# Token mixing in two passes over the last 64 rows of x: high and low halves stacked in one full tile

## The chip, the cores and the metric

The kernel runs on one core of one Trainium2 chip. The metric is the device time of one execution in microseconds (us), given as the median of several runs. Beside it stands one execution that the hardware profiler recorded; its span runs from the first to the last instruction.

## What is computed

Three layers follow each other, on batches of B = 4 sequences with S = 576 positions and 512 channels (8 heads of 64): causal attention with a cumulative bias, a gated feed-forward layer ("RWKV" channel mixing), and a mixer. Only the mixer bears on this case:

```
xt = x.transpose(0, 2, 1)
h  = maximum(xt @ w_tok1, 0) @ w_tok2        # token mixing: over the 576 positions, width 256
u  = x + h.transpose(0, 2, 1)
h2 = maximum(u @ w_ch1, 0) @ w_ch2           # channel mixing, width 1536
out = u + h2
```

All is float32. Products are made in float32r from split operands: a value is rounded to a high half (`hi`), and the low half (`lo`) is what the rounding left. A product of two values is then hi x hi + hi x lo + lo x hi, three passes of TensorE for one; lo x lo is left out.

## The kernel before, in words

Each engine has its own instruction stream, written out by hand in `rwkv_mixer_kernel` and ordered by slot tables; semaphores carry the order between engines. Attention and the gated layer share the first part of the kernel (slots 0 to `LAST_SLOT`). The mixer's first steps for batch 0 lie in the last turn of that part (`START_SLOTS`); the rest is a loop over batches whose order `mixer_order` gives: channel products (`ch`) of one batch, and between them, one at a time, the steps `x`, `tok`, `u` of the next batch and `out` of this one. The last batch is written out behind the loop.

The first product of the token mixing contracts over S = 576 rows: `NBLK` = 5 tiles, four of 128 rows and one of `REST` = 64 rows. The steps of one batch that the change touches:

- `x` (five times a batch): TensorE transposes a tile of `x_t` into a PSUM bank (line 836). ScalarE rounds it to the high half `xs[0][:, n]` (L1039). VectorE subtracts that from the bank, which gives the low half `xs[1][:, n]` (L1267), and adds to `a_free`. For the last tile all of this is on 64 partitions.
- `tok` (twice a batch, `TT` = 2 output tiles of 128 of the 256 columns of `w_tok1`): TensorE forms `bank[128, 512]` in 5 x 3 passes of 512 columns. `products` (L167 to L177) issues them; all its matmuls carry line 175. `rows_of=rows` (L843) cuts the last tile to 64 rows. For the first output tile a wait on `a_free` stands ahead of each row tile's passes. ScalarE's `h_hi` (L1042) and VectorE's `h_lo` (L1271) read the bank.
- `u`: the second product, by `w_tok2`; VectorE adds x (L1253).

Around a `tok` step in the loop stand channel products of 288 columns (`u_hi,c_hi` and so on), in the first batch value products of the gated layer (`k_hi,wv_hi`).

The weights `w_tok1` come in by two transfers that SP issues at L487 and L489, behind those of `w_ch1` and ahead of the stores of the gated layer's next to last step (`store_gated`, L466). ScalarE splits them in slot `W1_SLOT` of the last turn once `w1_in` reaches 32 (L1070 to L1072, recorded at L1033), VectorE forms the low halves (L1311, L1312, recorded at L1245), and TensorE waits for `w1_lo` = 2. In the trace all operands with names like w1 and w2, or c1 and c2, appear without their numbers (`w_hi`, `c_hi`). `w_ch2` is loaded once the gated products are done (L507), and GpSimd (POOL) splits it into `c_hi` and `c_lo` (L670, L673).

The functions, with the profile's line numbers:

Of the kernel before, what the change touches and what calls it, by code (L numbers as in the profile page):

```python
# [7 lines left out]
F32 = mybir.dt.float32  # L8
# [4 lines left out]
P = 128  # L13
B, HEADS, S, D = 4, 8, 576, 64
DM = HEADS * D
# [6 lines left out]
NBLK = -(-S // P)  # L22
REST = S - (NBLK - 1) * P
# [140 lines left out]
    return P if i < NBLK - 1 else REST  # L164


def products(nc, out, w, x, w_cols, x_cols, tiles, first=True, last=True, rows_of=None, wait=None):  # L167


    for n, (tw, tx) in enumerate(tiles):  # L170
        if wait is not None:
            wait(n)
        r = P if rows_of is None else rows_of(tw)
        for m, (a, b) in enumerate(((0, 0), (0, 1), (1, 0))):
            done = nc.tensor.matmul(out, w[a][0:r, tw, w_cols], x[b][0:r, tx, x_cols],  # L175
                                    start=first and n == 0 and m == 0, stop=last and n == len(tiles) - 1 and m == 2)
    return done  # L177


def same(tiles):  # L180
    return [(t, t) for t in tiles]
# [56 lines left out]
def rwkv_mixer_kernel(nc, q, k, v, s, mu_k, mu_r, w_k, w_v, w_r, w_tok1, w_tok2, w_ch1, w_ch2, out):  # L238
    with ExitStack() as ctx:
# [79 lines left out]
        w1, w1_raw = hi_lo("att", 1, "w1", [P, NBLK, DT])  # L319
# [3 lines left out]
        xs, _ = hi_lo("wrk", 1, "xs", [P, NBLK, DM])  # L323
# [42 lines left out]
        w1_in, w2_in, c1_in = sem("w1_in"), sem("w2_in"), sem("c1_in")  # L366
# [52 lines left out]
        def _(sp):  # L419
# [64 lines left out]
            for c in range(CT):  # L484
                sp.dma_start(c1_raw[:, c, :], c1_v[c, :, :]).then_inc(c1_in, 16)
            full = (NBLK - 1) * P
            sp.dma_start(w1_raw[:, 0:NBLK - 1, :],  # L487
                         w_tok1[0:full, :].rearrange("(c p) n -> p c n", p=P)).then_inc(w1_in, 16)
            sp.dma_start(w1_raw[0:REST, NBLK - 1, :], w_tok1[full:S, :]).then_inc(w1_in, 16)  # L489
            store_gated(STEPS - 2)  # L490
            sp.wait_ge(xm_lo, reach(STEPS - 1, 2 * CT, 2 * CT))
            sp.dma_start(w2_raw[:], w_tok2.rearrange("(c p) n -> p c n", p=P)).then_inc(w2_in, 16)
# [185 lines left out]
        def _(pe):  # L678
# [139 lines left out]
            def token(b, base, shift, kind, hf, n, nth):  # L818

                order = [e[:2] + e[3:] for e in mixer_order(True)] if shift else \  # L820
                    [(k, 1, m, u) for u, (k, _, m) in enumerate(START)]
                xs_split = {m: u + 1 for k, _, m, u in order if k == "x"}
                bank = t_bank[(nth + shift) % 2]

                if shift == 0 and nth < 2:
                    pe.wait_ge(t_free[nth], T_TOTAL[nth])
                elif nth == 0:
                    pe.wait_ge(a_free, base)
                else:
                    pe.wait_ge(a_free, base + (nth - 1))  # L830
                if kind == "x":
                    if n == 0:
                        pe.wait_ge(x_in, (b + 1) * 32)
                    pe.sem_inc(passed["pe"], 1)
                    for c in range(CT):
                        done = nc.tensor.transpose(bank[0:rows(n), c * P:(c + 1) * P],  # L836
                                                   x_t[:, c, n * P:n * P + rows(n)], ident[:])
                if kind == "tok":
                    if n == 0:
                        pe.wait_ge(w1_lo, 2)  # L840

                    done = products(nc, bank, w1, xs, slice(n * P, (n + 1) * P), slice(0, DM),
                                    same(range(NBLK)), rows_of=rows,  # L843
                                    wait=lambda t: pe.wait_ge(a_free, base + xs_split[t]) if n == 0 else None)
                if kind == "u":
                    if n == 0:
                        pe.wait_ge(w2_lo, 1)

                    done = products(nc, bank[:, 0:HALF], h1, w2, slice(n * P, (n + 1) * P),
                                    slice(hf * HALF, (hf + 1) * HALF), same(range(TT)),  # L850
                                    wait=lambda t: pe.wait_ge(a_free, base + nth - (TT - 1 - t))
                                    if n == 0 and hf == 0 else None)
                if kind == "out":
                    pe.wait_ge(y_added, reach(b * 2 + hf, CT, CT))
                    for c in range(CT):
                        done = nc.tensor.transpose(bank[0:TR, c * P:(c + 1) * P],  # L856
                                                   u_t[:, c, hf * HALF + n * TR:hf * HALF + (n + 1) * TR], ident[:])
                done.then_inc(a_filled, 1)
# [67 lines left out]
        def _(act):  # L926
# [104 lines left out]
            def split(loaded, n, raw, hi, done):  # L1031
                act.wait_ge(loaded, n)
                nc.scalar.activation(hi, raw, ACT.Copy).then_inc(done, 1)  # L1033
# [26 lines left out]
            for last in range(2):  # L1060
                step = STEPS - 2 + last
                for u in range(TURN_SLOTS):
                    gated(step, u)
                    mixes(GATE_AT + step * TURN_SLOTS + u)
                    if (last, u) in C1_SLOTS:
                        n = C1_SLOTS[last, u]
                        c, cols = n // 2, slice(n % 2 * DC // 2, (n % 2 + 1) * DC // 2)
                        split(c1_in, CT * 16, c1_raw[:, c, cols], c1[0][:, c, cols], c1_hi)
                    if last and u == W1_SLOT:
                        full = NBLK - 1  # L1070
                        split(w1_in, 32, w1_raw[:, 0:full, :], w1[0][:, 0:full, :], w1_hi)
                        split(w1_in, 32, w1_raw[0:REST, full, :], w1[0][0:REST, full, :], w1_hi)  # L1072
                    if last and u == W2_SLOT:
                        split(w2_in, 16, w2_raw[:], w2[0][:], w2_hi)
                    if last:
                        for _ in START_SLOTS.get(u, []):
                            start(next(uses))
# [19 lines left out]
        def _(dve):  # L1097
# [145 lines left out]
            def split(hi_done, n, raw, hi, lo, done):  # L1243
                dve.wait_ge(hi_done, n)
                nc.vector.tensor_tensor(lo, raw, hi.bitcast(F32), ALU.subtract).then_inc(done, 1)  # L1245
# [16 lines left out]
            def token(b, base, shift, kind, hf, n, nth):  # L1262
                bank = t_bank[(nth + shift) % 2]
                if kind == "x":
                    r = rows(n)
                    dve.wait_ge(xs_hi, b * NBLK + n + 1)
                    nc.vector.tensor_tensor(xs[1][0:r, n, :], bank[0:r, :], xs[0][0:r, n, :].bitcast(F32),  # L1267
                                            ALU.subtract).then_inc(a_free, 1)
                if kind == "tok":
                    dve.wait_ge(h1_hi, b * TT + n + 1)  # L1270
                    nc.vector.scalar_tensor_tensor(h1[1][:, n, :], bank, 0.0, h1[0][:, n, :].bitcast(F32),  # L1271
                                                   ALU.max, ALU.subtract).then_inc(a_free, 1)
                if kind == "u":
                    u_sum(bank, base + nth, hf, n)
                    u_low(b * 2 + hf, base + nth, hf, n)
                if kind == "out":
                    o = hf * 3 + n
                    dve.wait_ge(a_filled, base + nth + 1)
                    dve.wait_ge(out_stored[o % 2], (b * 3 + o // 2 + 1) * 16)
                    nc.vector.tensor_copy(o_sb[:, o % 2, :], bank[0:TR, :]).then_inc(a_free, 1)  # L1280
# [19 lines left out]
            for last in range(2):  # L1300
                step = STEPS - 2 + last
                for u in range(TURN_SLOTS):
                    gated(step, u, LAST_RECIPROCALS)
                    mixes(GATE_AT + step * TURN_SLOTS + u)
                    if (last, u) in C1_SLOTS:
                        n = C1_SLOTS[last, u]
                        c, cols = n // 2, slice(n % 2 * DC // 2, (n % 2 + 1) * DC // 2)
                        split(c1_hi, n + 1, c1_raw[:, c, cols], c1[0][:, c, cols], c1[1][:, c, cols], c1_lo)
                    if last and u == W1_SLOT:
                        full = NBLK - 1  # L1310
                        split(w1_hi, 1, w1_raw[:, 0:full, :], w1[0][:, 0:full, :], w1[1][:, 0:full, :], w1_lo)  # L1311
                        split(w1_hi, 2, w1_raw[0:REST, full, :], w1[0][0:REST, full, :], w1[1][0:REST, full, :],  # L1312
                              w1_lo)
                    if last and u == W2_SLOT:
                        split(w2_hi, 1, w2_raw[:], w2[0][:], w2[1][:], w2_lo)
                    if last:
                        for _ in START_SLOTS.get(u, []):
                            start(next(uses))
# [43 lines left out]
```

## Time and profile before

| | us |
|---|---|
| median of 3 runs | 945.97 |
| the 3 runs | 947.44, 945.97, 943.14 |
| profiled execution | 944.42 |
| its span | 942.6 |
| TensorE busy (PE), of the span | 889.1 (94%) |
| VectorE busy (DVE) | 518.8 (55%) |
| ScalarE busy (ACT) | 385.1 (41%) |
| GpSimd busy (POOL) | 397.0 (42%) |

The span is 1.8 us shorter than the time of the same execution; what lies outside it is start and end. In the rows PE is TensorE's matmuls, PEld its weight loads, which overlap them, and SPq the queue on which SP issues transfers. A row `psum<-xs_hi,w_hi 64*128 64x512` is a matmul with weights of 64 rows by 128 columns (here the x tile's or the weight tile's named operand) that streams 64 partitions by 512 columns. The durations of neighbouring matmuls overlap; the distance of their starts tells what one of them takes of the engine. "idle before" and an arrow name what the engine waited for.

### The profile page before, as it was taken

To read this page: it belongs to the slowest core of one execution; us is meant where nothing else is said; L and a number is where in the kernel's file an instruction comes from. 1 tells how busy PE (TensorE), PEld (TensorE's weight loads), DVE (VectorE), ACT (ScalarE), POOL (GpSimd) and SP (SyncE) were. 2 spreads that over 40 slices of the span, in tenths; PEclk is the share of its full clock that TensorE was granted. 3 is DMA by queue.
4 is the path that set the end of the run, shared out by engine and by line. 5 is a ranking of instruction groups with operands and counts; after the bars stand their busy time and mean duration, and the time that the engine had idled before them with its cause. 6 is when DMAs were issued, how large, how long until landed. Compare 5 with 4: busy or idle time off the path is not lost.

```text
span 942.6 us, 18975 instructions
## 1 busy us (share of the span) xinstructions
PE 889.1 (94%) x6693; PEld 827.3 (88%) x6693; DVE 518.8 (55%) x1228; ACT 385.1 (41%) x985; POOL 397.0 (42%) x684
## 2 busy tenths in 40 slices
PE   5886689999999999999999999999999999999997
PEld 4665578898889988988899989999999999999996
DVE  3666767878878788687866643322323232323222
ACT  2565566566665666655634521211121112111110
POOL 4575986867777678676647418000000000000000
PEclk9997999999999999999999999999999999999999
DMA  4661212041221312202041231100010001000000
GB/s 105 198 168 39 63 40 58 27 96 39 77 64 32 96 39 63 78 27 77 2 167 43 67 108 64 51 26 1 25 50 25 0 25 50 25 0 26 1 26 26
DMA packets 79981, 51.62 MB, mean 55 GB/s; under 512 B 60320, under 2 KB 69088, under 8 KB 79904
## 3 DMA queue, kind: packets, MB, share of 16 engines
q1 hardware_dynamic: 79904, 50.63, 18.8%
q8 instruction: 44, 0.72, 0.3%
q14 instruction: 33, 0.27, 0.1%
HBM read 41.10 MB, written 9.51 MB: 54 GB/s over the span
## 4 chain that ended last, share of the span: by engine, by line
PE 73%; issue 8%; POOL 7%; DVE 6%; ACT 3%; DMA 1%; SPq 1%; DVEq 0%; POOLq 0%; ACTq 0%
PE psum L175 55%; PE psum L762 6%; PE psum L718 4%; PE psum L733 3%; POOL sq L643 2%; ACT z L946 2%; DVE z L1133 2%; POOL v_hl L566 1%; PE psum L699 1%; DVE p_t L1151 1%; POOL z L580 1%; PE psum L856 1%; POOL k_lo L647 1%; PE psum L743 1%; PE psum L836 1%
## 5 line engine op out<-in xcount | busy, mean ns | idle before, releaser
L175 PE MATMUL psum<-u_hi,c_hi 128*128 128x288 f32 x384 | 116.2, 302 | 0.9 <-DVE u_lo L1259 0.8
L1284 DVE SCALAR_TENSOR_TENSOR hid_lo<-psum,hid_hi 128x288 fp32r<-128x288 f32 x96 | 43.9, 458 | 130.8 <-ACT hid_hi L1052 130.8
L1052 ACT ACTIVATE hid_hi<-psum 128x288 fp32r<-128x288 f32 x96 | 39.5, 412 | 182.7 <-PE psum L175 182.7
L175 PE MATMUL psum<-hid_hi,c_hi 128*128 128x288 f32 x384 | 113.9, 297 | 0.0
L175 PE MATMUL psum<-hid_hi,c_lo 128*128 128x288 f32 x384 | 113.3, 295 | 0.0
L175 PE MATMUL psum<-u_hi,c_lo 128*128 128x288 f32 x384 | 113.1, 295 | 0.0
L175 PE MATMUL psum<-hid_lo,c_hi 128*128 128x288 f32 x384 | 113.1, 295 | 0.0
L175 PE MATMUL psum<-u_lo,c_hi 128*128 128x288 f32 x384 | 113.0, 294 | 0.0
L580 POOL TENSOR_SCALAR z<-cum_k,cum_qp 128x128 f32<-128x128 f32 (+4 forms) x160 | 91.9, 583 | 49.3 <-DMA cum_k<-cum_scratch 35.1
L946 ACT ACTIVATE z<-z,z_min 128x128 f32<-128x128 f32 (+4 forms) x160 | 95.1, 596 | 36.4 <-DVE z_min L1133 36.1
L1133 DVE CUSTOM_DVE_ANT_0 z<-psum,z 128x128 f32<-128x128 f32 (+4 forms) x160 | 70.5, 478 | 24.3 <-PE psum L718 18.4
L175 PE MATMUL psum<-k_hi,wv_hi 128*128 128x288 f32 x256 | 80.1, 313 | 0.0
L175 PE MATMUL psum<-xm_hi,wk_hi 128*128 128x288 f32 x256 | 79.2, 309 | 0.0
L1151 DVE TENSOR_TENSOR p_t<-psum,p_t 128x512 fp32r<-128x512 f32 (+2 forms) x112 | 66.2, 609 | 23.3 <-ACT p_t L959 20.3
L718 PE MATMUL psum<-k_t,q_t 64*64 64x288 f32 (+4 forms) x576 | 66.6, 343 | 11.4 <-DVE z_min L1133 11.2
L643 POOL TENSOR_TENSOR sq<-rel 128x288 f32<-128x288 f32 x64 | 43.5, 680 | 77.0 <-ACT k_hi L1014 76.7
L175 PE MATMUL psum<-k_lo,wv_hi 128*128 128x288 f32 x256 | 75.5, 295 | 0.0
L175 PE MATMUL psum<-xm_lo,wk_hi 128*128 128x288 f32 x256 | 75.5, 295 | 0.0
L175 PE MATMUL psum<-k_hi,wv_lo 128*128 128x288 f32 x256 | 75.5, 295 | 0.0
L175 PE MATMUL psum<-xm_hi,wk_lo 128*128 128x288 f32 x256 | 75.2, 294 | 0.0
L175 PEld LDWEIGHTS psum<-u_hi,c_hi 128*128 128x128 f32 x384 | 72.1, 188 | 3.5 <-issue 2.1
L733 PE MATMUL psum<-ident,z 128*128 128x128 f32 (+2 forms) x480 | 61.7, 269 | 13.2 <-issue 11.9
(121 smaller groups left out, 2337.9 us busy)
## 6 DMA issues: line engine op xcount, KB each, us to landing
cum_k<-cum_scratch SPq DMA_DIRECT2D x32, 288.0 KB, 3.7
q_raw<-in_q SPq DMA_DIRECT2D x32, 144.0 KB, 2.6
k_raw<-in_k SPq DMA_DIRECT2D x32, 144.0 KB, 2.8
mixed_scratch<-gate SPq DMA_DIRECT2D x32, 144.0 KB, 1.8
x_t<-mixed_scratch SPq DMA_DIRECT2D x8, 576.0 KB, 4.4
out<-o_sb SPq DMA_DIRECT2D x24, 192.0 KB, 2.1
v_raw<-in_v SPq DMA_DIRECT2D x32, 128.0 KB, 2.4
c_raw<-in_moe_w_ch SPq DMA_DIRECT2D x4, 768.0 KB, 6.5
```

The source lines that it names most:

```text
L175: done = nc.tensor.matmul(out, w[a][0:r, tw, w_cols], x[b][0:r, tx, x_cols], start=first and n == 0 and m == 0, stop=last and n == len(til ...
L566: done = nc.gpsimd.tensor_tensor(v_hl[0:r, blocks, h, 1 - h, :], v_raw[0:r, blocks, h, :], v_hl[0:r, blocks, h, h, :].bitcast(F32), ALU.su ...
L580: done = nc.gpsimd.tensor_scalar(z_view(h, i), cum_k[0:r, h, 0:n], -1.0, cum_qp[0:r, i, h:h + 1], ALU.mult, ALU.add)
L643: nc.gpsimd.tensor_tensor(sq[:, f % 2, :], rel[:, f % 2, :], rel[:, f % 2, :], ALU.mult).then_inc(sq_ready, 1)
L718: done = nc.tensor.matmul(s_bank[h][0:SIZE[i], at:at + c1 - c0], q_t[hp, a, AT[i]:AT[i + 1]], k_t[hp, b, c0:c1], start=m == 0, stop=m == 2)
L733: done = nc.tensor.transpose(t_bank[bank][0:SIZE[k], n * r:(n + 1) * r], keys, ident[0:r, 0:r])
L762: done = nc.tensor.matmul(o_bank[h][:, q0:PART_W[part]], v_hl[:, b, h, :, :].rearrange("p l d -> p (l d)"), x, start=b == 0 and hl == 0, s ...
L946: nc.scalar.activation(w, w, ACT.Exp, bias=z_min[0:SIZE[i], h, i:i + 1], scale=-1.0, accum_out=z_sum[0:SIZE[i], p % 2, i, h:h + 1]).then_i ...
L1052: nc.scalar.activation(hid[0][:, f % 3, :], s_bank[f % 2][:, 0:HALF], ACT.Relu).then_inc(hid_hi, 1)
L1133: nc.vector.tensor_tensor_reduce(out=cols, in0=s_bank[h][0:r, at:at + n], in1=cols, scale=1.0, scalar=z_min[0:r, h, NBLK:NBLK + 1] if c0 e ...
L1151: nc.vector.tensor_tensor(lo, src, hi.bitcast(F32), ALU.subtract).then_inc(t_free[bank], 1)
L1284: nc.vector.scalar_tensor_tensor(hid[1][:, f % 3, :], s_bank[f % 2][:, 0:HALF], 0.0, hid[0][:, f % 3, :].bitcast(F32), ALU.max, ALU.subtra ...
```

## The change

The last 64 rows of x no longer stand as a high tile and a low tile of 64 rows each. The high half stays on partitions 0 to 63 of `xs[0]`'s last tile; VectorE writes the low half to partitions 64 to 127 of the same tile. The last 64 rows of `w_tok1` are loaded twice, to partitions 0 to 63 and 64 to 127, and split into `w1[0]` and `w1[1]` over all 128. Two passes over 128 rows then do the last tile: the first is w_hi x (x_hi, x_lo), the second w_lo x (x_hi, x_lo), which holds a product lo x lo that was left out before. `products` loses the argument `rows_of`, and the waits ahead of the tiles stay in place. SP issues one transfer more, and ScalarE waits for `w1_in` = 48.

```diff
--- before.py
+++ after.py
@@ -164,15 +164,14 @@
     return P if i < NBLK - 1 else REST
 
 
-def products(nc, out, w, x, w_cols, x_cols, tiles, first=True, last=True, rows_of=None, wait=None):
+def products(nc, out, w, x, w_cols, x_cols, tiles, first=True, last=True, wait=None):
 
 
     for n, (tw, tx) in enumerate(tiles):
         if wait is not None:
             wait(n)
-        r = P if rows_of is None else rows_of(tw)
         for m, (a, b) in enumerate(((0, 0), (0, 1), (1, 0))):
-            done = nc.tensor.matmul(out, w[a][0:r, tw, w_cols], x[b][0:r, tx, x_cols],
+            done = nc.tensor.matmul(out, w[a][:, tw, w_cols], x[b][:, tx, x_cols],
                                     start=first and n == 0 and m == 0, stop=last and n == len(tiles) - 1 and m == 2)
     return done
 
@@ -486,7 +485,8 @@
             full = (NBLK - 1) * P
             sp.dma_start(w1_raw[:, 0:NBLK - 1, :],
                          w_tok1[0:full, :].rearrange("(c p) n -> p c n", p=P)).then_inc(w1_in, 16)
-            sp.dma_start(w1_raw[0:REST, NBLK - 1, :], w_tok1[full:S, :]).then_inc(w1_in, 16)
+            for r in (0, REST):
+                sp.dma_start(w1_raw[r:r + REST, NBLK - 1, :], w_tok1[full:S, :]).then_inc(w1_in, 16)
             store_gated(STEPS - 2)
             sp.wait_ge(xm_lo, reach(STEPS - 1, 2 * CT, 2 * CT))
             sp.dma_start(w2_raw[:], w_tok2.rearrange("(c p) n -> p c n", p=P)).then_inc(w2_in, 16)
@@ -839,9 +839,14 @@
                     if n == 0:
                         pe.wait_ge(w1_lo, 2)
 
-                    done = products(nc, bank, w1, xs, slice(n * P, (n + 1) * P), slice(0, DM),
-                                    same(range(NBLK)), rows_of=rows,
-                                    wait=lambda t: pe.wait_ge(a_free, base + xs_split[t]) if n == 0 else None)
+                    full = NBLK - 1
+                    products(nc, bank, w1, xs, slice(n * P, (n + 1) * P), slice(0, DM), same(range(full)), last=False,
+                             wait=lambda t: pe.wait_ge(a_free, base + xs_split[t]) if n == 0 else None)
+                    if n == 0:
+                        pe.wait_ge(a_free, base + xs_split[full])
+                    for part in range(2):
+                        done = nc.tensor.matmul(bank, w1[part][:, full, n * P:(n + 1) * P], xs[0][:, full, :],
+                                                start=False, stop=part == 1)
                 if kind == "u":
                     if n == 0:
                         pe.wait_ge(w2_lo, 1)
@@ -1068,8 +1073,8 @@
                         split(c1_in, CT * 16, c1_raw[:, c, cols], c1[0][:, c, cols], c1_hi)
                     if last and u == W1_SLOT:
                         full = NBLK - 1
-                        split(w1_in, 32, w1_raw[:, 0:full, :], w1[0][:, 0:full, :], w1_hi)
-                        split(w1_in, 32, w1_raw[0:REST, full, :], w1[0][0:REST, full, :], w1_hi)
+                        split(w1_in, 48, w1_raw[:, 0:full, :], w1[0][:, 0:full, :], w1_hi)
+                        split(w1_in, 48, w1_raw[:, full, :], w1[0][:, full, :], w1_hi)
                     if last and u == W2_SLOT:
                         split(w2_in, 16, w2_raw[:], w2[0][:], w2_hi)
                     if last:
@@ -1264,7 +1269,8 @@
                 if kind == "x":
                     r = rows(n)
                     dve.wait_ge(xs_hi, b * NBLK + n + 1)
-                    nc.vector.tensor_tensor(xs[1][0:r, n, :], bank[0:r, :], xs[0][0:r, n, :].bitcast(F32),
+                    low = xs[1][:, n, :] if r == P else xs[0][r:2 * r, n, :]
+                    nc.vector.tensor_tensor(low, bank[0:r, :], xs[0][0:r, n, :].bitcast(F32),
                                             ALU.subtract).then_inc(a_free, 1)
                 if kind == "tok":
                     dve.wait_ge(h1_hi, b * TT + n + 1)
@@ -1309,8 +1315,7 @@
                     if last and u == W1_SLOT:
                         full = NBLK - 1
                         split(w1_hi, 1, w1_raw[:, 0:full, :], w1[0][:, 0:full, :], w1[1][:, 0:full, :], w1_lo)
-                        split(w1_hi, 2, w1_raw[0:REST, full, :], w1[0][0:REST, full, :], w1[1][0:REST, full, :],
-                              w1_lo)
+                        split(w1_hi, 2, w1_raw[:, full, :], w1[0][:, full, :], w1[1][:, full, :], w1_lo)
                     if last and u == W2_SLOT:
                         split(w2_hi, 1, w2_raw[:], w2[0][:], w2[1][:], w2_lo)
                     if last:
```

## Rows read from the trace of the kernel before

**Rows 1.** The page: busy time with share and instructions; granted TensorE clock in 40 slices.

```profile
PE 889.1 (94%) x6693; PEld 827.3 (88%) x6693; DVE 518.8 (55%) x1228; ACT 385.1 (41%) x985; POOL 397.0 (42%) x684
...
PEclk9997999999999999999999999999999999999999
```

**Rows 2.** Table of stretches: busy us of each engine, granted clock, DMA share, GB/s.

```profile
565.00:660.00 95.00, 94.08 (x685) 91.19 (x684) 30.04 (x58) 18.42 (x41) 20.70 (x21) 1.00 0.11 37
660.00:756.00 96.00, 95.93 (x704) 93.27 (x703) 29.82 (x61) 17.64 (x39) 0.00 (x0) 1.00 0.08 25
...
852.00:942.60 90.60, 83.78 (x634) 82.82 (x632) 24.80 (x53) 11.67 (x28) 0.00 (x0) 0.98 0.07 21
```

**Rows 3.** What TensorE waited for, 480 us to the end: total us, times, longest.

```profile
PE psum L856 <- DVE u_t L1334: 1.7, 1, 1.7
...
PE psum L175 <- DVE h_lo L1271: 0.8, 1, 0.8
```

**Rows 4.** TensorE's timeline in the loop: start us, duration us, line, operation.

```profile
627.24 0.39 PE L175 MATMUL psum<-xs_hi,w_hi 128*128 128x512 f32 x1
...
629.78 0.39 PE L175 MATMUL psum<-xs_hi,w_lo 128*128 128x512 f32 x1
630.10 0.50 PE L175 MATMUL psum<-xs_hi,w_hi 64*128 64x512 f32 x1
630.44 0.39 PE L175 MATMUL psum<-xs_lo,w_hi 64*128 64x512 f32 x1
630.67 0.39 PE L175 MATMUL psum<-xs_hi,w_lo 64*128 64x512 f32 x1
630.99 0.40 PE L175 MATMUL psum<-u_hi,c_hi 128*128 128x288 f32 x1
631.22 0.29 PE L175 MATMUL psum<-u_lo,c_hi 128*128 128x288 f32 x1
...
631.49 0.29 PE L175 MATMUL psum<-u_hi,c_hi 128*128 128x288 f32 x1
...
634.14 0.29 PE L175 MATMUL psum<-hid_hi,c_lo 128*128 128x288 f32 x1
634.27 0.39 PE L175 MATMUL psum<-xs_hi,w_hi 128*128 128x512 f32 x1
```

**Rows 5.** Timeline of TensorE's weight loads, first batch, first output tile.

```profile
554.24 0.18 PEld L175 LDWEIGHTS psum<-xs_hi,w_hi 64*128 64x128 f32 x1 [0.37 <-issue]
...
555.14 0.19 PEld L175 LDWEIGHTS psum<-k_hi,wv_hi 128*128 128x128 f32 x1 [0.37 <-issue]
```

**Rows 6.** TensorE's groups by form, 560 us on: busy us, mean ns of one.

```profile
L175 PE MATMUL psum<-xs_hi,w_hi 64*128 64x512 f32 x7 | 3.5, 499 | 0.0
```

**Rows 7.** TensorE's timeline, first batch, first output tile.

```profile
553.92 0.40 PE L175 MATMUL psum<-xs_hi,w_lo 128*128 128x512 f32 x1
...
555.38 0.30 PE L175 MATMUL psum<-k_lo,wv_hi 128*128 128x288 f32 x1
```

**Rows 8.** VectorE's timeline: the last tile's subtraction (first batch); a successor in the loop.

```profile
552.18 0.68 DVE L1267 TENSOR_TENSOR xs_lo<-psum,xs_hi 64x512 fp32r<-64x512 f32 x1 [1.35 <-ACT xs_hi L1039]
...
613.74 0.46 DVE L1284 SCALAR_TENSOR_TENSOR hid_lo<-psum,hid_hi 128x288 fp32r<-128x288 f32 x1 [0.35 <-ACT hid_hi L1052]
```

**Rows 9.** Timelines of SP's transfers and of ScalarE's split of w_tok1.

```profile
487.62 0.57 SPq L489 DMA_DIRECT2D w_raw<-in_moe_w_tok  x1
509.21 0.35 SPq L466 DMA_DIRECT2D mixed_scratch<-gate  x1
...
521.77 1.35 ACT L1033 ACTIVATE w_hi<-w_raw 128x1024 fp32r<-128x1024 f32 x2
523.52 0.41 ACT L1005 ACTIVATE gate<-psum 128x288 f32<-128x288 f32 x1 [0.40 <-PE psum L175]
```

**Rows 10.** GpSimd's timeline; line 175 by operand: ns min/median/max, first and last start.

```profile
562.84 1.29 POOL L673 TENSOR_TENSOR c_lo<-c_raw,c_hi 128x512 fp32r<-128x512 f32 x1
...
L175 PE MATMUL psum<-hid_hi,c_hi x384: 290/295/382, 571.2 to 933.6; 128*128 128x288 f32 x192
```

## The prediction

> **What bounds the kernel now.** I read the page first, for which engine sets the time and at which clock: TensorE (PE) is busy 94% of the span, and the row of the granted clock shows full speed after the opening [rows 1]. The change touches work from 487 us on, so I next read the table of stretches. From 565 us to the end TensorE runs with hardly a gap: 94.08 of 95.00 us, 95.93 of 96.00 us in each of the next two stretches (one of them is shown), all at a granted clock of 1.00, the 2.4 GHz level; only the stretch with the end of the kernel falls to 83.78 of 90.60 us [rows 2]. VectorE is busy for less than a third there. Then I read what TensorE waited for from 480 us on. The list is short, and the longest items are one wait of 1.7 us on an addition into u_t at the very end and one of 0.8 us on h_lo [rows 3]. So behind the token mixing's first product, time that TensorE saves is saved from the end: every other engine follows it, and no transfer or queue sets its pace.
>
> Last I read the timeline of TensorE pass by pass, because only starts tell what a pass costs: the duration of a pass (0.39 us) overlaps that of the next. In the loop's first batch, the twelve passes of one token tile over 128 rows start from 627.24 to 629.78 us, so one costs (629.78 - 627.24) / 11 = 0.231 us. Then come the three passes over 64 rows, and the spacing is no longer even: 0.32 us from the last full pass to the first short one, then 0.34, 0.23, then 0.32 to the next group, whose first pass over 288 columns takes 0.23 us instead of the 0.135 us that such a pass takes (631.22 to 631.49 us is two of them) [rows 4]. The step down to 64 rows costs (0.32 - 0.231) + (0.34 - 0.231) = 0.20 us, and the step back up (0.32 - 0.231) + (0.23 - 0.135) = 0.18 us. The short passes are thus no cheaper than full ones, and they bring 0.38 us of their own. The weight load shows how: the first load over 64 rows starts only with its matmul, after 0.37 us in which no weights were loaded, and so does the first load over 128 rows behind the block [rows 5]; elsewhere a load is under way while the pass before it streams. It is not the wait on the semaphore ahead of the last tile: only the first of the two output tiles has that wait, while the mean of all seven recorded first short passes from 560 us on, of both output tiles, is as long as this one, 499 ns [rows 6].
>
> **The passes.** From the start of the last full pass to the start of the second pass of the next group is 631.22 - 629.78 = 1.44 us in the loop [rows 4] and 555.38 - 553.92 = 1.46 us for the first batch [rows 7]. There are two such blocks a batch, eight in all: two in the first batch (551 to 561 us) and six in the loop. After the change the same stretch holds three full passes (the last of the earlier tiles, and two of the merged tile) and one of 288 columns: 3 x 0.231 + 0.135 = 0.83 us. The gain is 0.63 us x 2 + 0.61 us x 6 = **4.9 us**. Of it 8 x 0.231 = 1.8 us is the pass removed, and 3.1 us the two steps of shape. The trace has no such merged tile; the nearest row for its passes is the full pass of the same 512 columns, 0.231 us, and I take that. Upper bound: they keep the whole 0.38 us of the steps, which leaves 1.8 us of gain. Lower bound: nothing in the rows makes a 512-column pass shorter than 0.23 us.
>
> Two rules of the Trainium skill differ here. "TensorE: Matmul & The Clock Gate", section on LDWEIGHTS, says that a weight load's time goes with its columns and that its row count does not matter; taken alone, it makes the steps none of the rows' business, and the sum would be the 1.8 us of the removed passes. "TensorEngine Tiling (Array Packing)", under the key properties of its tiling modes, says that a change of tiling mode drains the engine; by that rule the sum stays 4.9 us, and the trace agrees with a stall at each of the two steps.
>
> **The low half of the last 64 rows.** VectorE's subtraction keeps its shape, 64x512, and now writes partitions 64 to 127 from inputs on 0 to 63. The row of before is 0.68 us from 552.18 us [rows 8]. No VectorE row crosses halves, so I bound it between 0.68 us and twice that; I take 0.68. In the first batch it ends at 552.86 us and its reader now comes at 553.92 + 0.23 = 554.15 us, a cover of 1.3 us, wider than the 0.68 us of the upper bound. In the loop the instruction queued behind it, a hid_lo, starts at 613.74 us after 0.35 us of idle time [rows 8], 16 us ahead of its readers at 630.10 us [rows 4]. The idle time would hide half of a doubling; the other half would have to hold TensorE through the ring of three hid tiles. Cost: 0, at worst 0.3 us a batch, 1 us in all.
>
> **The extra load of w_tok1's last rows.** SP issues one more transfer of 64 KB; the present one takes 0.57 us of its queue at 487.62 us, and the next transfer behind it, which waits for gate, is issued at 509.21 us [rows 9]. So 21 us of waiting cover it. Without that cover it would put 0.57 us into the store of gate, on which a chain to TensorE hangs. ScalarE's split, which now waits for three transfers instead of two, starts at 521.77 us [rows 9], over 30 us after the issue. Splitting 128 rows by 256 columns instead of 64 by 256 costs nothing by the rows of ScalarE: 64 more partitions work side by side, and 0.40 us idle stands behind the pair of splits [rows 9]. Lower bound 0, upper bound 0.1 us.
>
> **What is late next.** TensorE reaches the first product with c2 about 1.2 us earlier. Its first c_lo starts at 562.84 us and takes 1.29 us, so it is ready at 564.1 us, against a need at 571.2 us [rows 10]; the load is itself released by TensorE and comes 0.6 us earlier. The 0.8 us on h_lo [rows 3] follows the end of the second output tile and stays as long as it is. The additions and the transfers of the tail follow TensorE too. None gives back any of the gain.
>
> **Sum.** The profiled execution took 944.42 us, with a span of 942.6 us. Less 4.9 us that is 939.5 us. The median of the three runs, 945.97 us, lies 1.55 us above it, so on the median's scale the forecast is **941.0 us**, which is 0.52% less. The three runs lie between 943.14 and 947.44 us, so a measurement of this kernel can tell about 0.5% (4.7 us) from no change. The forecast stands nearly on that line.
>
> **Rivals.**
> (a) Only the pass goes; the stalls stay. They would come from something else about the last tile (where it lies, or the turn from one group to the next), and the merged tile would show them too. For it: the trace shows no tile of 128 rows in this place. Against: where a block begins, TensorE goes from one group of products to another and from 288 to 512 columns without a gap (634.14 to 634.27 us [rows 4], a plain 0.13 us), and the stall comes once at each change of row count and nowhere inside the block. Time: 945.97 - 1.8 = 944.1 us. Chance 0.12. The LDWEIGHTS rule of the Trainium skill named above would give this number.
> (b) The subtraction across halves runs twice as long and is no longer covered in the loop: up to 1 us given back, 942.0 us. Chance 0.08.
> (c) Slower: TensorE's granted clock falls in the loop. The merged passes put data on all 128 rows where 64 idled. The place is 565 to 852 us, now at 1.00 [rows 2]; the opening, where the clock row has 7 and 9 [rows 1], shows that it can fall in this kernel. At the 1.2 GHz level each microsecond of full-speed work takes one more, so the gain is used up when 4.9 us of work fall to it, and the kernel is slower by over 0.5% from 9.6 us of work on; a stretch of 12 us gives 945.97 - 4.9 + 12 = 953 us. Against: 12 of every 15 passes of the same tile already use all rows, at 1.00. Chance 0.03.
>
> **How the numbers follow.** Forecast as worked out 0.77, (a) 0.12, (b) 0.08, (c) 0.03. The forecast's own spread is about 0.3 us by the readings and 1 to 1.5 us by the runs. The range reaches from 939.0 up to (a), 944.3 us, which leaves out (c) and the ends of the spread. Faster by over 0.5% is a true gain of over 4.7 us: somewhat over half of the main case (0.45 of 0.77), and little of the others (0.05): 0.5. Slower is (c): 0.03. The rest, 0.47, is within 0.5%.
>
> **What would show it.** On TensorE's timeline: per output tile, fourteen passes at an even 0.23 us, no 64-row pass, no weight load that starts together with its matmul behind the twelfth pass, and 0.83 us where 1.44 us stood. A spacing over 0.3 us there means (a). VectorE's 64x512 subtraction at 0.68 us; over 1 us points to (b). The stretches 565 to 852 us at a clock of 1.00; less is (c). The same 0.8 us wait on h_lo, some 1 us earlier on the clock. The forecast is wrong if TensorE shows new idle time in the loop, or if the start of the loop, rather than its length, has moved.

## The result, and the profile after

| | before | after |
|---|---|---|
| median | 944.92 us (9 runs, 941.93 to 947.44) | 940.63 us (9 runs, 936.12 to 943.14) |
| profiled execution, span | 944.42, 942.6 us | 942.80, 940.9 us |

The ratio of the runs is 0.9951, with a 95% interval of 0.9929 to 0.9972. The changed kernel is faster, by 4.3 us in the medians; 941.0 us was forecast from a median of three, 945.97 us. Whether the gain is more or less than 0.5% the interval can't tell. In a later comparison the same two kernels had a ratio of 0.9967 (0.9942 to 0.9992). So both intervals lie below 1 and say "faster", and the size of each part has to come from the traces.

The page of the changed kernel, the parts that answer to [rows 1]:

```profile
PE 884.8 (94%) x6685; PEld 826.9 (88%) x6685; DVE 523.5 (56%) x1228; ACT 385.6 (41%) x985; POOL 398.5 (42%) x684
...
PEclk9997799999999999999999999999999999999998
```

TensorE has 8 matmuls less, one for each output tile, and is busy 4.3 us less. The table of stretches answers to [rows 2]:

```profile
565.00:660.00 95.00, 94.02 (x689) 92.03 (x689) 31.92 (x61) 19.17 (x43) 22.42 (x23) 1.00 0.13 43
660.00:756.00 96.00, 95.93 (x711) 94.41 (x710) 30.38 (x63) 17.66 (x39) 0.00 (x0) 1.00 0.08 25
...
852.00:940.90 88.90, 82.53 (x622) 81.60 (x620) 23.50 (x49) 11.27 (x27) 0.00 (x0) 0.97 0.07 21
```

The loop is as full as before and still at a granted clock of 1.00, the 2.4 GHz level; 96 us now hold 711 matmuls where they held 704. TensorE's timeline in the loop's first batch, the place of [rows 4] (start us, duration us):

```profile
628.98 0.39 PE L174 MATMUL psum<-xs_hi,w_hi 128*128 128x512 f32 x1
...
631.53 0.40 PE L174 MATMUL psum<-xs_hi,w_lo 128*128 128x512 f32 x1
631.76 0.40 PE L848 MATMUL psum<-xs_hi,w_hi 128*128 128x512 f32 x1
632.00 0.40 PE L848 MATMUL psum<-xs_hi,w_lo 128*128 128x512 f32 x1
632.23 0.29 PE L174 MATMUL psum<-u_hi,c_hi 128*128 128x288 f32 x1
632.37 0.30 PE L174 MATMUL psum<-u_lo,c_hi 128*128 128x288 f32 x1
```

The two merged passes are those of line 848. The spacing is even, (631.53 - 628.98) / 11 = 0.232 us over the full tiles and 0.23 to 0.24 us around the merged ones, and the first pass of 288 columns takes 0.14 us instead of 0.23. From the last full pass to the second pass of the next group is 632.37 - 631.53 = 0.84 us, where 1.44 us stood. TensorE's weight loads, the place of [rows 5]:

```profile
556.17 0.19 PEld L174 LDWEIGHTS psum<-xs_hi,w_lo 128*128 128x128 f32 x1
556.40 0.19 PEld L848 LDWEIGHTS psum<-xs_hi,w_hi 128*128 128x128 f32 x1
556.63 0.19 PEld L848 LDWEIGHTS psum<-xs_hi,w_lo 128*128 128x128 f32 x1
556.87 0.19 PEld L174 LDWEIGHTS psum<-k_hi,wv_hi 128*128 128x128 f32 x1
```

No load here has idle time of 0.37 us ahead of it any more. From 548 us on, the kernel before had 16 such gaps in its weight loads, 5.7 us in all, two for each output tile; the changed kernel has none. The loads themselves kept their length: 0.18 us over 64 rows [rows 5], 0.19 us over 128. Last, what TensorE waited for from 480 us on (total us, times, longest), the place of [rows 3]:

```profile
PE psum L861 <- DVE u_t L1339: 1.7, 1, 1.7
PE psum L174 <- DVE h_lo L1277: 1.0, 1, 1.0
PE psum L174 <- DVE u_lo L1264: 0.8, 1, 0.8
```

The wait on h_lo has grown from 0.8 to 1.0 us. The kernel before had the wait on u_lo too, as long as that on h_lo, though the prediction did not name it:

```profile
PE psum L175 <- DVE u_lo L1259: 0.8, 1, 0.8
```

Both waits come up again below.

**A finer measure.** The chain of work that ended last passes through marks that both kernels share: the exponential of gate in the last turn, the second h_hi of the first batch, and the additions of y behind the first half of each batch. Of the kernel before:

```profile
521.17 0.42 ACT gate L1005
...
560.70 0.61 ACT h_hi L1042
...
661.00 1.19 DVE u_t L1334 x3
...
756.52 1.19 DVE u_t L1334 x3
...
852.05 1.19 DVE u_t L1334 x3
```

and of the changed kernel:

```profile
562.15 0.61 ACT h_hi L1047
...
661.56 1.19 DVE u_t L1339 x3
...
755.91 1.19 DVE u_t L1339 x3
...
850.29 1.19 DVE u_t L1339 x3
```

Its gate mark, from ScalarE's timeline, is at 523.63 us. This gives three stretches: A, from gate to the second h_hi (both output tiles of the first batch); B, from there to the first y mark (the start of the channel mixing, and the two output tiles of one loop pass); C, one further loop pass, twice. All runs of this study, by these marks, in us:

| kernel | gate mark | A | B | C, twice |
|---|---|---|---|---|
| before | 521.17 | 39.53 | 100.30 | 95.52, 95.53 |
| changed | 523.63 | 38.52 | 99.41 | 94.35, 94.38 |
| changed, once more | 518.82 | 38.51 | 101.51 | 94.37, 94.34 |
| three_full | 518.63 | 38.98 | 99.58 | 94.85, 94.87 |
| second_short | 519.60 | 39.08 | 100.60 | 95.14, 95.15 |
| rows_96 | 516.68 | 39.00 | 99.71 | 94.81, 94.76 |
| two_visits | 520.03 | 40.34 | 101.97 | 96.36, 96.35 |
| low_half_twice | 517.35 | 38.49 | 99.73 | 94.35, 94.38 |
| split_later | 523.17 | 38.51 | 98.30 | 94.35, 94.35 |
| before_split_later | 517.29 | 39.52 | 99.52 | 95.53, 95.52 |

C repeats within 0.05 us, A of one kernel within 0.03 us. The gate mark lies behind 500 us of work that is the same in all these kernels but for one transfer at 490 us, and still it moves by 7 us from one execution to the next, more than the change is worth. The clock has a part in it: from 60 to 120 us the mean granted clock was between 0.74 and 0.83, and the two executions with 0.74 have the two latest gate marks; what else moves it was not looked into. This scatter of whole executions is why C and A are the measure here. B repeats less well, which is taken up with the last experiments.

From gate to the end of the span the change saved (942.6 - 521.17) - (940.9 - 523.63) = 4.16 us: 1.01 in A, 0.89 in B, 1.17 and 1.15 in the two C, and nothing (-0.06) behind them. The second execution of the changed kernel gives only (942.6 - 521.17) - (938.1 - 518.82) = 2.15 us, and all that it lacks is in B.

### The profile page after: what moved, and what is told of

It reads as the page before. It is cut to its first block, busy times and chain, and to the rows that moved or that the text cites. A ratio compares the mean times of both kernels' runs of the same rounds, so it can differ in the third digit from the quotient of the medians.

```text
span 940.9 us, 18960 instructions
## 1 busy us (share of the span) xinstructions
PE 884.8 (94%) x6685; PEld 826.9 (88%) x6685; DVE 523.5 (56%) x1228; ACT 385.6 (41%) x985; POOL 398.5 (42%) x684
## 4 chain that ended last, share of the span: by engine, by line
PE 73%; issue 8%; POOL 7%; DVE 6%; ACT 3%; DMA 1%; SPq 1%; DVEq 0%; POOLq 0%; ACTq 0%
PE psum L174 55%; PE psum L762 6%; PE psum L718 4%; PE psum L733 3%; POOL sq L643 2%; ACT z L951 2%; POOL v_hl L566 1%; PE psum L699 1%; DVE z L1138 1%; DVE p_t L1156 1%; POOL z L580 1%; PE psum L861 1%; POOL k_lo L647 1%; PE psum L743 1%; PE psum L836 1%
## 5 line engine op out<-in xcount | busy, mean ns | idle before, releaser
L964 ACT ACTIVATE p_t<-psum 128x512 fp32r<-128x512 f32 (+2 forms) x112 | 57.4, 533 | 40.3 <-PE psum L733 36.0
```

The lines of the kernel that those rows point to most:

```text
L964: nc.scalar.activation(hi, src, ACT.Copy).then_inc(t_hi[bank], 1)
```

## The experiments

**Three full passes.** Taken apart from the removed pass: does height alone take the stalls away?

```diff
-                    for part in range(2):
+                    for m, part in enumerate((0, 1, 1)):
                         done = nc.tensor.matmul(bank, w1[part][:, full, n * P:(n + 1) * P], xs[0][:, full, :],
-                                                start=False, stop=part == 1)
+                                                start=False, stop=m == 2)
```

> The changed kernel with a third pass over the merged tile: the second pass, w_lo x (x_hi, x_lo), is made twice, so the output holds that product twice. It has as many passes as the kernel before (15 per output tile), all over 128 rows. Measure: the period of the loop, from the second u_t addition behind one batch to that behind the next, 95.52 us before and 94.37 us after the change (two output tiles each). Theory (the steps of row count cost 0.38 us per output tile, a pass 0.23 us): 94.37 + 2 x 0.23 = 94.83 us, passes spaced evenly at 0.23 us; in all 0.69 us less than before per loop pass, the median about 2.4 us under that of before. Rival (the stalls belong to the place of the last tile or to the turn to the next group, and the whole gain was the pass): 95.52 us, as before.

Measured: 94.85 and 94.87 us a loop pass, and even spacing. The rival's 95.52 us is out. With the passes of the kernel before, fifteen, a loop pass is 0.66 us shorter than before: by this run 0.33 us per output tile is the price of the two steps, and (94.86 - 94.365) / 2 = 0.25 us that of a pass. The median was 940.78 us, ratio to before 0.9969 (0.9942 to 0.9997).

**The second pass over 64 rows.** The other way round: as few passes as after the change, with the steps back.

```diff
-                    for part in range(2):
-                        done = nc.tensor.matmul(bank, w1[part][:, full, n * P:(n + 1) * P], xs[0][:, full, :],
+                    for part, r in enumerate((P, REST)):
+                        done = nc.tensor.matmul(bank, w1[part][0:r, full, n * P:(n + 1) * P], xs[0][0:r, full, :],
                                                 start=False, stop=part == 1)
```

> The changed kernel, with the second pass of the merged tile over the 64 high rows alone (w_lo x x_hi; the small lo x lo product is left out as in the kernel before). The passes are as few as after the change (14), but both steps of row count are back, the step down now between the two passes of the tile. Theory (steps cost): 94.37 + 2 x 0.38 = 95.13 us a loop pass, about 1.9 to 2.6 us over the changed kernel in all, with 0.32 and 0.34 us between the starts around the short pass. Rival (row count does not matter for weight load or pass): 94.37 us, as after the change.

Measured: 95.14 and 95.15 us, against 95.13 by the theory and 94.37 by the rival. A pass over half the rows makes the tile 0.39 us longer, so this run puts the pair of steps a little higher than the last one did. Its timeline in the loop, last full passes and the short one:

```profile
628.48 0.40 PE L174 MATMUL psum<-xs_hi,w_lo 128*128 128x512 f32 x1
628.71 0.40 PE L848 MATMUL psum<-xs_hi,w_hi 128*128 128x512 f32 x1
629.04 0.50 PE L848 MATMUL psum<-xs_hi,w_lo 64*128 64x512 f32 x1
```

The step down moved with the row count: 0.23 us to the merged tile's first pass, 0.33 us to its second. The median was 941.84 us, ratio 0.9975 (0.9953 to 0.9997). The lo x lo product has no part in this time: in the next run, passes over 96 rows take no less than passes over 128 did.

**Ninety-six rows.** Does any change of the row count stall, or only the change to 64 rows?

```diff
-                    for part in range(2):
-                        done = nc.tensor.matmul(bank, w1[part][:, full, n * P:(n + 1) * P], xs[0][:, full, :],
-                                                start=False, stop=part == 1)
+                    for m, part in enumerate((0, 1, 1)):
+                        done = nc.tensor.matmul(bank, w1[part][0:96, full, n * P:(n + 1) * P], xs[0][0:96, full, :],
+                                                start=False, stop=m == 2)
```

> As the run with three full passes, but all three passes of the merged tile take 96 of its 128 rows (half of the low rows is left out, and the w_lo pass is made twice). Theory 1 (what stalls is a change between the array as one tile of 128 rows and tiles of 64; 96 rows still count as the first): evenly 0.23 us, 94.83 us a loop pass, as with three full passes. Theory 2 (any change of the row count stalls): 0.32 to 0.34 us around the block as before the change, 95.5 us a loop pass.

Measured: 94.81 and 94.76 us, as with three full passes. In the timeline:

```profile
624.93 0.40 PE L174 MATMUL psum<-xs_hi,w_lo 128*128 128x512 f32 x1
625.16 0.40 PE L848 MATMUL psum<-xs_hi,w_hi 96*128 96x512 f32 x1
625.40 0.62 PE L848 MATMUL psum<-xs_hi,w_lo 96*128 96x512 f32 x2
625.87 0.30 PE L174 MATMUL psum<-u_hi,c_hi 128*128 128x288 f32 x1
```

0.23 us from 128 rows to 96, 0.24 us inside, and (625.87 - 625.40) / 2 = 0.235 us for each of the last two: no stall at either edge. So a change of row count is not enough; the change to 64 rows is what stalls. That fits the Trainium skill, "TensorEngine Tiling (Array Packing)", whose tiling modes have 128, 64 or 32 rows and whose key properties say that a change of mode drains the engine. That a pass over 96 rows stays in the mode of 128 is inferred from this run; the page names no mode between 64 and 128. The median was 938.83 us, ratio 0.9956 (0.9929 to 0.9983).

**Two visits.** The kernel before with the same fifteen passes, one short one issued ahead of the last full one; the core of the edit:

```diff
+    order = [(n, m) for n in range(len(tiles)) for m in range(3)]
+    if rows_of is not None:
+        order.remove((4, 0))
+        order.insert(order.index((3, 2)), (4, 0))
```

> The kernel before, with the same fifteen passes in another order: the first 64-row pass (hi x hi) is issued ahead of the last full pass, the other two behind it. The output is the same. There are now two steps down and two up per output tile. Theory (each change of row count stalls): 95.52 + 2 x 0.38 = 96.28 us a loop pass, about 3 us over the kernel before in all. Rival (the stall belongs to the last tile's place or to its turn to the next group): 95.52 us, and no stall around the pass that was moved.

Measured: 96.36 and 96.35 us a loop pass, 0.83 us over the kernel before, where 0.76 was expected and 0 by the rival. The timeline:

```profile
630.10 0.40 PE L182 MATMUL psum<-xs_lo,w_hi 128*128 128x512 f32 x1
630.42 0.49 PE L182 MATMUL psum<-xs_hi,w_hi 64*128 64x512 f32 x1
630.85 0.49 PE L182 MATMUL psum<-xs_hi,w_lo 128*128 128x512 f32 x1
631.27 0.49 PE L182 MATMUL psum<-xs_lo,w_hi 64*128 64x512 f32 x1
631.61 0.39 PE L182 MATMUL psum<-xs_hi,w_lo 64*128 64x512 f32 x1
```

The starts are 0.32, 0.43, 0.42 and 0.34 us apart. Each step costs about 0.1 us on either side of the pass that makes it, and where a lone pass stands between two steps both fall on it. The extra pair of steps costs 0.83 / 2 = 0.42 us per output tile. The median was 947.85 us, 1.0047 (1.0016 to 1.0078) of before: slower, with the same work.

**The low half twice.** Does the subtraction across halves cost TensorE anything, once it is made twice?

```diff
+                    if r != P:
+                        nc.vector.tensor_tensor(xs[1][r:2 * r, n, :], bank[0:r, :], xs[0][0:r, n, :].bitcast(F32),
+                                                ALU.subtract)
                     nc.vector.tensor_tensor(low, bank[0:r, :], xs[0][0:r, n, :].bitcast(F32),
```

> The changed kernel, with the low half of the last 64 rows computed twice: once more to partitions 64 to 127 of the unused low tile, ahead of the real one. It doubles VectorE's work at that place, 0.69 us more in each batch. Theory (covered by 1.3 us in the first batch and by the ring of hid tiles in the loop): 94.36 us a loop pass, no new wait of TensorE. Rival (the prediction's case (b)): up to 0.3 us a loop pass more.

Measured: 94.35 and 94.38 us a loop pass, A at 38.49 us: the doubled work costs nothing. In the changed kernel itself the four subtractions took 684 ns in the mean, where those of the kernel before took 0.68 us [rows 8]: the write to the other half of the partitions has no price of its own:

```profile
L1273 DVE TENSOR_TENSOR xs_hi<-psum,xs_hi 64x512 fp32r<-64x512 f32 x4 | 2.7, 684 | 1.4 <-ACT xs_hi L1044 1.3
```

The median of the run with the low half twice was 941.13 us, ratio 0.9961 (0.993 to 0.9993).

**The split of w_ch2 held back.** B gained 0.89 us, less than the 1.16 us of a loop pass, though it holds the same two output tiles. VectorE's timelines showed where: in the kernel before, the first u_lo of the first batch takes 0.50 us, in the changed one 0.82. The second then ends at 567.00 us, and the group of passes that reads it starts on TensorE at 567.05 us, 0.36 us behind the one before it instead of 0.13. The last two are long in both kernels (1.92 and 1.94 us for the pair).

```profile
563.95 0.50 DVE L1259 TENSOR_TENSOR u_lo<-u_t,u_hi 128x288 fp32r<-128x288 f32 x1
```

```profile
565.39 0.82 DVE L1264 TENSOR_TENSOR u_lo<-u_t,u_hi 128x288 fp32r<-128x288 f32 x1
...
567.29 1.94 DVE L1264 TENSOR_TENSOR u_lo<-u_t,u_hi 128x288 fp32r<-128x288 f32 x2
```

GpSimd splits w_ch2 at the same time (here from 563.90 us on). The edit, with the changed kernel run once more beside it:

```diff
+            pool.wait_ge(u_lo, CT)
             for f in range(HT):
                 if f % C2_GROUP == 0:
                     pool.wait_ge(c2_in[f // C2_GROUP], C2_GROUP * 16)
```

> The changed kernel itself, beside the three that follow. 94.36 us a loop pass; first u_lo subtractions of the first batch between 0.45 and 1.2 us long, depending on where GpSimd's split of w_ch2 falls.

> The changed kernel, with GpSimd's split of w_ch2 held back until the first four u_lo subtractions of the first batch are done (one wait more on GpSimd). Theory (VectorE's u_lo, which reads two SBUF operands, is slowed while GpSimd splits c2, and TensorE waits for it at the start of the channel mixing; this gave back 0.3 us of the first batch's gain): all four u_lo take 0.45 to 0.50 us, where the last two took 0.97 each; TensorE's wait on u_lo shrinks from 0.8 us to nearly nothing, and from the second h_hi of the first batch to the first y addition behind the loop's first pass 99.41 us become about 98.1 us. GpSimd then starts near 568 us and has c_lo 0 by 570.0 us, ahead of its reader at about 571.5 us. Rival (u_lo is long for a reason of its own): 99.41 us, or longer where TensorE now waits for c_lo. Loop pass 94.36 us in both.

Measured: VectorE's timeline with the wait,

```profile
564.93 0.45 DVE L1265 TENSOR_TENSOR u_lo<-u_t,u_hi 128x288 fp32r<-128x288 f32 x1
565.74 0.45 DVE L1265 TENSOR_TENSOR u_lo<-u_t,u_hi 128x288 fp32r<-128x288 f32 x1
566.53 0.45 DVE L1265 TENSOR_TENSOR u_lo<-u_t,u_hi 128x288 fp32r<-128x288 f32 x1
567.20 0.46 DVE L1265 TENSOR_TENSOR u_lo<-u_t,u_hi 128x288 fp32r<-128x288 f32 x1 [0.22 <-ACT u_hi L1052]
```

and that of the changed kernel once more,

```profile
560.58 0.70 DVE L1264 TENSOR_TENSOR u_lo<-u_t,u_hi 128x288 fp32r<-128x288 f32 x1
561.57 1.17 DVE L1264 TENSOR_TENSOR u_lo<-u_t,u_hi 128x288 fp32r<-128x288 f32 x1
563.03 0.49 DVE L1264 TENSOR_TENSOR u_lo<-u_t,u_hi 128x288 fp32r<-128x288 f32 x1
563.69 1.29 DVE L1264 TENSOR_TENSOR u_lo<-u_t,u_hi 128x288 fp32r<-128x288 f32 x1 [0.16 <-ACT u_hi L1051]
```

With GpSimd quiet every u_lo takes 0.45 us, TensorE no longer waits for one, and B is 98.30 us instead of 99.41; the expected 98.1 was near. The transfers of w_ch2 are not what slows u_lo: the DMA engines were 95% busy from 564 to 568 us in the run with the wait as well.

In its second execution the changed kernel needed 101.51 us for B, 2.1 us more than in its first. TensorE waited 1.4 us for u_lo there instead of 0.8. The larger part is something else. TensorE's timeline:

```profile
565.53 0.34 PE L174 MATMUL psum<-u_hi,c_hi 128*128 128x288 f32 x1
565.67 0.44 PE L174 MATMUL psum<-u_lo,c_hi 128*128 128x288 f32 x1
565.91 0.44 PE L174 MATMUL psum<-u_hi,c_lo 128*128 128x288 f32 x1
566.15 0.44 PE L174 MATMUL psum<-u_hi,c_hi 128*128 128x288 f32 x1
```

The passes of 288 columns start 0.24 us apart instead of 0.13, fourteen of them, up to 569.03 us. The granted clock from 566 to 568 us was 0.50, the 1.2 GHz level. That costs 14 x (0.24 - 0.13) = 1.5 us, and with the 0.6 us of longer waits it makes up the 2.1 us. Before the clock fell, TensorE had waited 1.0 us for h_lo and twice for u_lo, 0.62 and 0.79 us. In none of the nine other executions did it fall between 510 and 850 us, though the one with two visits had 0.8 us of waits on h_lo and 1.4 us on u_lo; so why it fell here is not shown.

B less the mean of C takes the two output tiles out and leaves the start of the channel mixing. With the split held back it is 3.95 us here and 4.00 us in the run below. With the split beside u_lo it lies between 4.7 and 5.6 us in seven executions of all kinds, kernel before (4.8) and changed kernel (5.0) among them, and at 7.1 us in the one whose clock fell, of which 1.5 us are the clock. So the split beside u_lo costs 0.7 to 1.7 us.

In the medians the version with the wait stands at 940.46 us, ratio 0.9953 (0.9926 to 0.9981), beside 942.15 us and 0.9967 (0.9942 to 0.9992) for the changed kernel in the same comparison. Those intervals overlap widely; that it beats the changed kernel rests on stretch B of one profile against two, not on the medians.

**The same wait in the kernel before.**

> The kernel before, with the same wait on GpSimd as in the run with the later split, to see what the change is worth without GpSimd beside u_lo. Theory: 95.52 us a loop pass; from the second h_hi of the first batch to the first y addition behind the loop's first pass 1.16 us more than in the changed kernel with that wait (the two output tiles of one loop pass), where without the wait the two kernels differ by 0.89 us (100.30 and 99.41). Rival (the 0.27 us have another cause): the difference stays at 0.89 us.

Measured: B 99.52 us, so the difference to the changed kernel with the wait is 1.22 us, not 0.89: close to the theory's 1.16 and away from the rival's 0.89, by one execution of each. From gate to the end the two differ by (938.0 - 517.29) - (939.3 - 523.17) = 4.58 us: what the change is worth with GpSimd out of the way. With its wait the kernel before is at 946.65 us, ratio 1.0004 (0.9979 to 1.0029); the medians don't see it.

## Why the prediction was right, and where its terms were off

**What bounds the kernel.** Right. TensorE stays full in the loop, and what it saves there arrives at the end: behind the first y mark the span shrank by (942.6 - 661.00) - (940.9 - 661.56) = 2.26 us, and the two loop passes in it by 2.32 us. One thing limits it: in one of the two executions of the changed kernel the granted clock fell to 0.50 for about 3 us at the start of the channel mixing, and 1.5 us of the gain went with it.

**The stalls.** The main choice, to count the steps of row count as gone, was right: 3.1 of the forecast 4.9 us hung on it. Rival (a), which the LDWEIGHTS rule of the Trainium skill ("TensorE: Matmul & The Clock Gate") alone would give, allows 2 x 0.231 = 0.46 us for a loop pass; both executions of the changed kernel show about 1.16 us, and "three full passes" shows the stalls gone with all passes kept. The loads took as long over 64 rows as over 128, as that rule has it; the time went where the first load behind each step started late. The split between the two terms is less sure than their sum: a step pair is 0.33 us by three full passes, 0.39 by the short second pass and 0.42 by the two visits (forecast 0.38), a pass 0.25 us by the first of these (0.231). Their sum is 0.58 us per output tile in the loop, where 0.61 was forecast; over six tiles that is 0.2 us of the shortfall.

**The first batch, A.** Forecast 2 x 0.63 = 1.26 us, measured 1.01. The step that failed is that the 0.8 us on h_lo "follows the end of the second output tile and stays as long as it is". Behind the second output tile TensorE only gets three passes on before it has to wait for h_lo, so the step back up to 128 rows (0.18 us) already lay inside that wait. Taking it away made the wait 1.0 us instead of 0.8. The wait ends by the end of the tile's last pass, not by what TensorE does behind it: from the start of the second h_hi to the pass that waited for h_lo it is 562.08 - 560.70 = 1.38 us before and 563.52 - 562.15 = 1.37 us after. 1.26 - 0.18 = 1.08 us is left, against 1.01 measured.

**The start of the channel mixing, B.** The sentence "none gives back any of the gain" was wrong, by 0.3 us. The prediction passed over the 0.8 us wait on u_lo in the answer from which it took the one on h_lo, and asked of GpSimd only whether c_lo would be ready (it is, by 7 us) and not what its work does to VectorE. The load of w_ch2 is released between the two output tiles of the first batch, so it gains on the first alone, 0.6 us from the gate mark, and u_lo 1.0 us. u_lo then overlapped another part of the split, and TensorE waited for it. That the split is what lengthens u_lo is shown by the two runs that hold it back. That the change itself makes it worse is not shown: B less C spreads by 0.9 us over the executions with the split beside u_lo, more than the 0.3 us, so these are one draw.

**Sum.** 4.9 us forecast, less 0.2 us from the size of the loop's terms, 0.2 us in A, most of it the wait on h_lo, and 0.3 us from u_lo: 4.2 us, and 4.16 was measured from the gate mark on. The agreement holds for this pair of executions; the second of the changed kernel, with its longer waits and its lower clock, comes to 2.15 us.

**The covered edits.** Right: the extra transfer takes SP 1.36 us for both instead of 0.57 us for one, at 490.12 us, and the next one is issued at 511.77 us; the subtraction across halves costs nothing even when doubled. Rival (b) is out: the loop pass does not move. Rival (c) did not come in the profile compared here, whose clock is 1.00 from 565 us to 852 us. It can't be called out altogether: the second execution of the changed kernel fell to 0.50 near 566 us. It fell nearly 9 us behind the merged passes of the first batch, with three waits in between, and all merged passes ran at 1.00, so nothing ties it to the rows that the merged tile fills. From 576 to 850 us all ten executions ran at 1.00.

**The range and the chances.** The median fell 0.4 us below the forecast, while the median of the kernel before itself went from 945.97 us (three runs) to 944.92 us (nine). The time was met partly by that luck; the difference, 4.3 us, was 0.6 us less than forecast, and came out on the other side of the line of 4.7 us, on which the forecast had put half its chance.

## What to carry to other kernels

Read matmuls by the distance of their starts, at both edges of a group: a short tile can cost more than a full one, here 0.33 to 0.42 us for the pair of steps beside 0.23 to 0.25 us for a pass. Where a contraction leaves a rest of 64 rows, fill it up with something useful (a second half of a split operand); 96 rows were as good as 128, and nothing between 64 and 96 was tried. And ask of an engine that is ahead of time not only when it delivers but whom it slows down while it works. Last, compare two executions of the same kernel, and their clocks stretch by stretch, before a difference of one stretch is put down to a cause.

## What had not been expected of the hardware

- From 128 to 96 rows TensorE does not stall (0.23 us between starts), from 128 to 64 it does (0.32 to 0.34 us at each edge). A lone pass between two such changes takes 0.42 to 0.43 us. Each change goes with 0.37 us in which no weights are loaded.
- VectorE's subtraction of two SBUF operands of 128x288 takes 0.45 us with GpSimd idle (and w_ch2's transfers under way) and up to 1.29 us beside GpSimd's tensor_scalar and tensor_tensor on 128x512. The subtractions that read PSUM and one SBUF operand (hid_lo, 0.46 us) kept their length in the same stretch. In the other direction GpSimd's tensor_scalar went from 0.62 to 0.83 us. Which resource they share was not tried.
- The granted clock of TensorE fell to 0.50 for about 3 us in the middle of the kernel in one of ten profiles, behind waits of 1.0, 0.62 and 0.79 us, and the passes of 288 columns went from 0.13 to 0.24 us. An execution with waits nearly as long kept its clock.
